# Expert outputs keep their features in the partitions; GpSimd applies the token weights

**Trace summary.** The page is one execution under the profiler, slowest core; times in us unless marked ns, Lnnn a source line. Parts: engine busy times, 40 slices in busy tenths (PEclk is TensorE's granted clock), DMA queues, the critical chain, the costliest instruction groups (busy, mean ns, idle before and its releaser), DMA issues.

```text
span 842.3 us, 18286 instructions
## 1 busy us (share of the span) xinstructions
PE 770.3 (91%) x6640; PEld 689.3 (82%) x6640; DVE 516.6 (61%) x1449; ACT 285.3 (34%) x725; POOL 94.5 (11%) x135
## 2 busy tenths in 40 slices
PE   2777989999999989899999999999999998989995
PEld 2554888898888878899787888899888897889995
DVE  3993688446666478736666468844666658863321
ACT  0111576421111367522111157732111146742210
POOL 9984000010000000001000000001000000000000
PEclk8995999999999999999999999999999999999998
DMA  9984200003534400001435220000253030000000
GB/s 179 169 178 77 76 1 2 2 1 57 77 58 71 103 1 2 1 1 39 58 68 65 60 76 1 2 2 20 39 75 58 2 95 0 2 1 1 20 20 19
DMA packets 123121, 37.46 MB, mean 44 GB/s; under 512 B 118512, under 2 KB 118752, under 8 KB 123024
## 3 DMA queue, kind: packets, MB, share of 16 engines
q1 hardware_dynamic: 116512, 25.58, 19.0%
q0 software_dynamic: 3344, 10.23, 3.9%
q10 hardware_dynamic: 3168, 0.39, 0.5%
HBM read 25.17 MB, written 4.72 MB: 35 GB/s over the span
## 4 chain that ended last, share of the span: by engine, by line
PE 73%; DVE 11%; issue 6%; ACT 5%; DMA 2%; SPq 2%; DVEq 0%; POOL 0%; ACTq 0%; POOLq 0%
PE psum L1035 18%; PE psum L1048 17%; PE psum L928 6%; PE psum L895 4%; PE psum L897 4%; PE psum L977 4%; PE psum L931 3%; PE psum L965 3%; PE psum L1008 3%; PE psum L872 2%; DVE x_all L604 2%; DMA ld<-in_k_dram 2%; PE psum L852 2%; PE psum L907 2%; DVE nm L725 2%
## 5 line engine op out<-in xcount | busy, mean ns | idle before, releaser
L1035 PE MATMUL psum<-qk,w 128*128 128x256 f32 x1296 | 184.2, 286 | 0.0
L1048 PE MATMUL psum<-w,qk 128*128 128x384 f32 x864 | 179.5, 344 | 0.2
L1035 PEld LDWEIGHTS psum<-qk,w 128*128 128x128 f32 x1296 | 168.6, 188 | 2.6 <-issue 1.2
L1048 PEld LDWEIGHTS psum<-w,qk 128*128 128x128 f32 x864 | 145.0, 188 | 3.6 <-issue 2.3
L786 DVE SCALAR_TENSOR_TENSOR qk<-psum,qk 128x256 fp32r<-128x256 f32 x144 | 60.9, 423 | 139.6 <-ACT qk L564 138.2
L564 ACT ACTIVATE qk<-psum 128x256 fp32r<-128x256 f32 x144 | 55.2, 383 | 251.3 <-PE psum L1035 251.3
L491 ACT ACTIVATE x_all<-psum 128x512 fp32r<-128x512 f32 (+3 forms) x152 | 65.8, 455 | 134.5 <-PE psum L897 110.0
L604 DVE TENSOR_TENSOR x_all<-psum,x_all 128x512 fp32r<-128x512 f32 (+3 forms) x152 | 75.5, 510 | 37.4 <-ACT x_all L491 35.5
L604 DVE TENSOR_TENSOR qk<-psum,qk 64x384 fp32r<-64x384 f32 (+1 forms) x88 | 48.9, 556 | 41.5 <-ACT qk L491 40.4
L526 ACT ACTIVATE fs<-psum,nm 128x640 f32<-128x640 f32 (+2 forms) x96 | 60.9, 635 | 25.3 <-DVE nm L725 24.4
L965 PE MATMUL psum<-ident,fs 128*128 128x128 f32 x336 | 54.5, 279 | 10.9 <-DVE x_all L604 6.0
(11 more groups left out here) (113 smaller groups left out, 1061.0 us busy)
## 6 DMA issues: line engine op xcount, KB each, us to landing
q_swap<-qk SPq DMA_DIRECT2D x32, 192.0 KB, 3.3
ld<-in_alpha_dram SPq DMA_DIRECT2D x24, 192.0 KB, 3.3
ld<-in_q_dram SPq DMA_DIRECT2D x24, 192.0 KB, 4.2
ld<-in_k_dram SPq DMA_DIRECT2D x24, 192.0 KB, 4.5
stage<-in_moe_w_ch_dram POOLq DMA_DIRECT2D x12, 384.0 KB, 4.8
out_dram<-x_wide POOLq DMA_DIRECT2D x24, 192.0 KB, 2.4
ldv<-in_v_dram SPq DMA_DIRECT2D x22, 96.0 KB, 4.3
ldv<-in_v_dram SPq DMA_DIRECT2D x22, 64.0 KB, 3.5
```

The lines of the kernel that those rows point to most:

```text
L1035: ins = mm(bank(B_UP[m % 2], MT), w1[:, wa, kt, f * P:(f + 1) * P], xnt[:, xa, kt, c0:c0 + MT], start=kt == 0 and wa == xa == HI, stop=kt ...
L1048: ins = mm(bank(B_ACC[t], DM), hid(m)[:, ha, t * P:(t + 1) * P], w2[:, wa, f, :], start=f == 0 and ha == wa == HI, stop=f == FT - 1 and wa ...
```

**Timings so far.**

- median of 3 runs: 841.92 us
- profiled execution, its own time: 843.98 us
- its span: 842.3 us
- TensorE busy: 770.3 us (91%)
- VectorE busy: 516.6 us (61%)
- ScalarE busy: 285.3 us (34%)
- GpSimd busy: 94.5 us (11%)
- mean granted TensorE clock: 0.981
- chain that ended last: TensorE 73%, VectorE 11%, issue 6%, ScalarE 5%

**Task.**

```python
for e in range(E):                                  # E = 4, Hd = 64
    q, k, v = x @ wq[e], x @ wk[e], x @ wv[e]
    scores = scale * (q @ k.transpose(0, 2, 1))     # causal mask
    a = softmax(scores)
    ye = a @ v @ wo[e]
    for kk in range(K):                             # K = 2
        mask = topk[:, :, kk] == e
        out += mask[..., None] * w[:, :, kk:kk + 1] * ye
...
xn = (x - mu) / np.sqrt(var + 1e-06) * g_ln
ch = np.maximum(xn @ w_ch1, 0.0) @ w_ch2            # 384 -> 1536 -> 384
return x + ch
```

**Modification.** The two parts of v lie so that for even experts the sum's rows are 0 to 63 and for odd experts 64 to 127, and two experts (a pair of units) share one tile `osum`: ScalarE copies one half of a unit's result to it, VectorE adds the other from PSUM. GpSimd spreads one over the row sum times the token weight over 64 columns (`weigh`), TensorE transposes that, ScalarE copies it out (`share`), and GpSimd multiplies it into `osum` and splits the product into the two parts of `ont`. "back" and "turn_on" are gone, "join" is new, the lists of norm steps are shorter, and GpSimd follows the lists of steps too. Buffers are laid out anew.

```diff
+    PAIRS = EP * NU
+    OR = 3
...
-        return ([[("turn_on", a)], []] + more + [[("wo", a)], [("stats", a)], [("turn_on", z)], [("xn", a)]] + more
-                + [[("wo", z)], [("turn_xn", a)], [("stats", z)], []] + more + [[("xn", z)], [("turn_xn", z)]])
+        return ([[("wo", a)], []] + more + [[("stats", a)], [("wo", z)], [("xn", a)]] + more
+                + [[("stats", z)], [("turn_xn", a)], []] + more + [[("xn", z)], [("turn_xn", z)]])
...
-            MIXTURE.append(("back", n // 2 - 1))
+            MIXTURE.append(("join", n // 2 - 1))
...
-        vh = sb("vh", [P, NC, E, 2, HD], fp32r)
-
-        fs = sb("fs", [P, 7 * 512])
+
...
-        on = fs[:, 0:1536].rearrange("p (n c) -> p n c", n=NC)
-        xn = fs[:, 4 * E * HD:4 * E * HD + DM]
-        px = [fs[:, 1536 + T * r:1536 + T * (r + 1)] for r in range(2)]
-        ot = [fs[:, 3072 + 256 * r:3328 + 256 * r] for r in range(2)]
-        ont = sb("ont", [P, 2, EP * P], fp32r)
+
+        ont = sb("ont", [P, OR, 2, MT], fp32r)
+        px = sb("px", [P, 2, T])
+        osum = sb("osum", [P, 2, MT])
+        share = sb("share", [P, MT])
+        xn = sb("xn", [P, DM])
...
+            def mixture(step, n, b):
+                if step == "values" and n % 2 == 1:
+
+                    q = n // 2
+                    if q == 0:
+                        pool.wait_ge(s["gate_step"], (b + 1) * GATE_STEPS)
+                    pool.wait_ge(s["rs_fix"], 2 * (b * PAIRS + q) + 2)
+                    if q > 0:
+                        pool.wait_ge(s["share_done"], b * PAIRS + q)
+                    k, c0 = q % EP, tile_at(4 * q)[1]
+                    g.tensor_tensor(weigh[:, :, :].rearrange("p c (a d) -> p c a d", a=2),
+                                    rs[:, 4 * q:4 * q + 4].rearrange("p (a c) -> p c a", a=2)
+                                    .unsqueeze(3).to_broadcast([P, 2, 2, HD]),
+                                    gw[:, c0:c0 + 2, 2 * k:2 * k + 2].unsqueeze(3).to_broadcast([P, 2, 2, HD]),
+                                    ALU.mult).then_inc(s["scl_done"], 1)
+                elif step == "join" and n % 2 == 1:
+                    q = n // 2
+                    pool.wait_ge(s["sum_done"], b * UNITS + n + 1)
+                    pool.wait_ge(s["share_out"], b * PAIRS + q + 1)
+                    if q >= OR:
+                        pool.wait_ge(s["wo_done"], b * NC + 2 * ((q - OR) // EP) + 2)
+                    g.tensor_tensor(ont[:, q % OR, HI, :], osum[:, q % 2, :], share[:, :], ALU.mult)\
+                        .then_inc(s["ont_hi"], 1)
+                    g.tensor_tensor(osum[:, q % 2, :], osum[:, q % 2, :], share[:, :], ALU.mult)\
+                        .then_inc(s["ont_mul"], 1)
+                    pool.wait_ge(s["ont_hi"], b * PAIRS + q + 1)
+                    pool.wait_ge(s["ont_mul"], b * PAIRS + q + 1)
+                    g.tensor_tensor(ont[:, q % OR, LO, :], osum[:, q % 2, :], ont[:, q % OR, HI, :].bitcast(fp32),
+                                    ALU.subtract).then_inc(s["ont_lo"], 1)
+                elif step == "stats":
+                    w, r = n, n % 2
                     pool.wait_ge(s["eps_done"], b * NC + w + 1)
-                    r = w % 2
                     if w >= 2:
                         pool.wait_ge(s["xn_done"], b * NC + w - 1)
                     g.tensor_tensor(rstd[:, r:r + 1], veps[:, r:r + 1], minus_half[:, :], ALU.pow)\
                         .then_inc(s["rstd_done"], 1)
+
...
-                        ins = copy(vh[:, x, :, HI, :],
-                                   bank(B_PROJ[n % 4], E * HD).rearrange("p (e d) -> p e d", e=E))
+                        ins = copy(v_high[:, x, :, :, :],
+                                   bank(B_PROJ[n % 4], E * HD).rearrange("p (k a d) -> p k a d", k=EP, a=2))
...
                 elif step == "values":
-                    u = n
+
+                    u, q, even = n, n // 2, n % 2 == 0
                     act.wait_ge(s["av_done"], b * UNITS + u + 1)
-                    if u >= 2:
-                        act.wait_ge(s["j_done"], b * UNITS + u - 1)
-                    copy(ot[u % 2], bank(B_AV, 2 * P)).then_inc(s["ot_done"], 1)
-                elif step == "turn_on":
-                    w = n
-                    act.wait_ge(s["onT_done"], b * NC + w + 1)
-                    if w > 0:
-                        act.wait_ge(s["wo_done"], b * NC + w)
-                    copy(ont[:, HI, :], bank(B_T, EP * P)).then_inc(s["ont_hi"], 1)
+                    if q >= 2:
+                        act.wait_ge(s["ont_lo"], b * PAIRS + q - 1)
+                    to, fr = (slice(0, HD), slice(HD, P)) if even else (slice(HD, P), slice(0, HD))
+                    copy(osum[to, q % 2, :], psum[fr, B_AV, 0:MT]).then_inc(s["half_done"], 1)
+                elif step == "join" and n % 2 == 1:
+                    q = n // 2
+                    act.wait_ge(s["share_done"], b * PAIRS + q + 1)
+                    if q > 0:
+                        act.wait_ge(s["ont_mul"], b * PAIRS + q)
+                    copy(share[:, :], bank(B_ON, MT)).then_inc(s["share_out"], 1)
...
-                        low(vh[:, x, :, LO, :], vh[:, x, :, HI, :],
-                            bank(B_PROJ[n % 4], E * HD).rearrange("p (e d) -> p e d", e=E))
+                        low(v_low[:, x, :, :, :], v_high[:, x, :, :, :],
+                            bank(B_PROJ[n % 4], E * HD).rearrange("p (k a d) -> p k a d", k=EP, a=2))
...
-                elif step == "values":
-
+                elif step == "values" and n % 2 == 1:
+
+                    q = n // 2
+                    cols = rs[:, 4 * q:4 * q + 4]
+                    dve.wait_ge(s["exp_done"], b * TILES + 4 * q + 4)
+                    vec.tensor_scalar_add(cols, cols, 1e-9).then_inc(s["rs_fix"], 1)
+                    dve.wait_ge(s["rs_fix"], 2 * (b * PAIRS + q) + 1)
+                    vec.reciprocal(cols, cols).then_inc(s["rs_fix"], 1)
+                elif step == "join":
                     u = n
-                    cols = rs[:, 2 * u:2 * u + 2]
-                    dve.wait_ge(s["exp_done"], b * TILES + 2 * u + 2)
-                    vec.tensor_scalar_add(cols, cols, 1e-9).then_inc(s["rs_fix"], 1)
-                    dve.wait_ge(s["rs_fix"], 2 * (b * UNITS + u) + 1)
-                    vec.reciprocal(cols, cols).then_inc(s["rs_fix"], 1)
-                elif step == "back":
-                    u = n
-                    if u == 0:
-                        dve.wait_ge(s["gate_step"], (b + 1) * GATE_STEPS)
-                    dve.wait_ge(s["rs_fix"], 2 * (b * UNITS + u) + 2)
-                    dve.wait_ge(s["j_done"], b * UNITS + u + 1)
-                    for sl in range(2):
-                        e, i = tile_at(2 * u + sl)
-                        ins = vec.tensor_scalar(on[:, i, e * HD:(e + 1) * HD], psum[:, B_ON, sl * HD:(sl + 1) * HD],
-                                                rs[:, 2 * u + sl:2 * u + sl + 1], gw[:, i, e:e + 1],
-                                                ALU.mult, ALU.mult)
-                    ins.then_inc(s["on_done"], 1)
-                elif step == "turn_on":
-                    dve.wait_ge(s["ont_hi"], b * NC + n + 1)
-                    low(ont[:, LO, :], ont[:, HI, :], bank(B_T, EP * P)).then_inc(s["ont_lo"], 1)
+                    rows = slice(HD * (u % 2), HD * (u % 2) + HD)
+                    dve.wait_ge(s["half_done"], b * UNITS + u + 1)
+                    vec.tensor_tensor(osum[rows, u // 2 % 2, :], psum[rows, B_AV, 0:MT], osum[rows, u // 2 % 2, :],
+                                      ALU.add).then_inc(s["sum_done"], 1)
...
                     if u > 0:
-                        pe.wait_ge(s["ot_done"], b * UNITS + u)
+                        pe.wait_ge(s["sum_done"], b * UNITS + u)
                     for j in range(last_j + 1):
                         lo_col = P if j == last_j else 0
                         for a in (HI, LO):
-                            ins = mm(psum[:, B_AV, lo_col:2 * P], vh[:, j, e, :, :].rearrange("p a d -> p (a d)"),
+                            ins = mm(psum[:, B_AV, lo_col:2 * P], vh[:, j, e // 2, 2 * (e % 2):2 * (e % 2) + 2, :].rearrange("p a d -> p (a d)"),
                                      probs_t[:, u % 2, a, j, lo_col:2 * P],
                                      start=j == 0 and a == HI, stop=j == last_j and a == LO)
                     ins.then_inc(s["av_done"], 1)
-                elif step == "back":
-                    u = n
-                    pe.wait_ge(s["ot_done"], b * UNITS + u + 1)
-                    if u > 0:
-                        pe.wait_ge(s["on_done"], b * UNITS + u)
+                elif step == "join" and n % 2 == 1:
+
+                    q = n // 2
+                    pe.wait_ge(s["scl_done"], b * PAIRS + q + 1)
+                    if q > 0:
+                        pe.wait_ge(s["share_out"], b * PAIRS + q)
                     for sl in range(2):
```

(97 more changed lines are left out.)

**Effect.** Run time went up by 3.8%.

The kernel after takes 874.36 us (median; 870.02 to 875.2), against 841.25 us before on the same chip: 1.0383 times as long, 95% interval 1.0349 to 1.0418. The forecast was 828 us.

What follows compares the result with a forecast made beforehand. Where the change acts, the prediction took no engine as full, the chain alternating between TensorE and VectorE with ScalarE copies. Saving 18 us, less 4 us of projection waits, it forecast 828 us, range 816 to 840.

Steps and rivals of the forecast that it cites:

- TensorE must wait twice a batch, some 0.5 us each: Before the output projection, GpSimd's three operations in a row (1.9 us) make TensorE wait: 4 us lost in all.
- One unit's four records hold the chain for 0.39 us; 48 units make 18.7 us: In the mixture, removing the matmuls that join and turn an expert's output halves frees 18.7 us of TensorE.
- the forecast 18 us: Net saving in the mixture and following norm steps, 4.5 us a batch, after allowing for overlapping TensorE and VectorE savings.
- VectorE's saving: Scaling, `ont` split and half the row-sum work go, 48 adds come: net 26 us less, 6.5 us a batch.
- Contention between GpSimd and VectorE: A busy GpSimd may slow VectorE beside it; not in the rows, some microseconds held in the range's upper end.
- The way to slower that was named: GpSimd serving in order delays VectorE and TensorE 2 us more at 24 pairs, 48 us, about 870 us; slower 0.14.

**Why the prediction was wrong.**

The change made the kernel 3.8% slower (841.25 to 874.36 us), where a fall to 828 us was forecast. The main cause is that two new results now hold up TensorE in its fixed order of steps. The larger one is GpSimd's: three operations in a row, 2.54 us from VectorE's add to the output projection. The smaller one is VectorE's: the PSUM bank of the values comes free only with its add. With the projection one slot later the kernel took 849.11 us, with the add ahead of VectorE's split 865.02 us, with both 838.43 us, so the two together are the whole loss.

- **"TensorE must wait twice a batch, some 0.5 us each": mis-sized.** The place was right, but the eight waits were 11.7 us, 1.5 us each, and they cost about 22 us: with a single GpSimd product in place of the three operations, and all else in its place, the kernel took 852.15 us and these waits were 0.8 us. The estimate took GpSimd's row for 1.9 us, and left 0.5 us of it uncovered, without rows for what covers the rest. The row took 2.54 us (operations of 0.73 to 0.75 us, not 0.62), and what stands between in TensorE's order covered little of it: the values of the next unit wait for the very add at which GpSimd's row begins, so only their 0.68 us ran beside it, and TensorE stood for 1.82 us. The Trainium skill, page "GPSIMD Engine Reference", section "Engine selection", calls GpSimd about two times slower than VectorE for elementwise operations with two inputs; the trace has 730 ns for GpSimd's split beside the 424 ns of VectorE's split of the same 256 columns before, 1.7 times.

- **What a stall costs besides its own length was left out.** The next scores stand behind the projection, so that VectorE runs dry: VectorE's waits for scores rose from 7.0 to 49.9 us, and moving the projection one slot later, and nothing else, took 10.7 us off the waits of the values for the add. TensorE's clock fell too: in the 15 us from 330 us on it was busy for 10.49 us, and in the next 15 us the granted clock was 0.78, part of them at 1.2 GHz. Six projection matmuls took 2.29 us at one such place and 1.25 us elsewhere. With the single GpSimd product the same matmuls were busy 8.5 us less, at a mean granted clock of 0.985 instead of 0.971. The Trainium skill, "TensorE: Matmul & The Clock Gate", Part 1, names 1.2 and 2.4 GHz as the clock's idle and busy states and has the choice follow how busy TensorE has been recently; the trace agrees, with 1.00 in the tile stage before and 0.78 as the mean of the 15 us after the idle stretch.

- **That the values wait for VectorE's add was not in the sum at all.** Before, ScalarE's copy to SBUF gave the bank back; after, the add does, and it stands in VectorE's order behind the split of a whole tile. These waits were 28.4 us in 30 places. That a release behind the split can cost as much as this was shown in the kernel before: with one wait more, for VectorE's scaling behind the split, and nothing of the change, it took 867.43 us instead of 840.3. That wait also stands behind the joining matmuls, so it is no measure of the add. In the kernel after, the add ahead of the split saved only 9 us, since 17.9 us came back as waits for the split itself; with the projection moved as well it saved 11 us.

- **"One unit's four records hold the chain for 0.39 us; 48 units make 18.7 us": wrong step.** These matmuls, which join the two halves, were one of the two savings behind the forecast 18 us. Without them, and with the waits for them moved to the operations beside them, the kernel before took 840.23 us, 0.9984 times as long (0.9963 to 1.0005). They filled time in which TensorE would have waited for VectorE's split of the probabilities: its busy time fell by 16.6 us, and its two waits for the split rose by 15.0 us. The chain that ended last passed through them, but a chain with a parallel branch nearly as long gives nothing back when one of its pieces goes.

- **VectorE's saving: right as a sum of groups, worth little.** The scaling (28.2 us) and the split of `ont` (10.2 us) went, the row-sum work fell from 15.5 to 8.1 us, and the add came with 20.0 us: 25.8 us less, where 26 were forecast. VectorE's busy time, in which operations that overlap count once, fell by only 14.8 us (516.6 to 501.8). And TensorE had shown no wait for the scaling that went, but waited 28.4 us for the add that came. The work was less, and its place worse.

- **Contention between GpSimd and VectorE was not the cause.** VectorE's split of 512 columns, which reads PSUM, took 691 ns beside 688 before, the row maxima of 768 columns 955 beside 954 ns, with GpSimd busy 160.9 us instead of 94.5. With both orders mended the kernel did all of GpSimd's work (161.9 us) in 838.43 us.

- **The way to slower that was named** (GpSimd in order, 2 us at each of 24 pairs, 870 us) gave nearly the measured time, but by a sum that does not hold: TensorE waited for `ont` at 8 places, not 24, and the rest came from the add, the empty pipeline and the clock.

How the 33 us divide between the two causes is not a fixed split: moving the projection saved 25 us alone and 27 us once the add was first, the add 9 and 11 us. With both mended there is still no gain: TensorE is busy 17.3 us less than in the kernel before (753.0 and 770.3 us), but its waits for the split are 21.0 us there (11.6 before), and 8.3 us are spent on GpSimd's results. No run takes these waits away, so that they are what ate the gain is not shown.

**What to carry to other kernels.**

A saving on the critical chain counts only up to the next branch: before pricing an instruction by its piece of the chain, look at what the engine would wait for if it were gone. When a change moves the release of a buffer to another engine, look up where the releasing instruction stands in that engine's order, and behind what. Work that goes to a slower idle engine needs independent work in the consumer's order to cover its whole row, and work that waits for the same event covers only its own length (0.68 of 2.54 us here).

**What was not expected of the hardware.**

GpSimd's two-input operations on 256 columns took 730 to 747 ns; a third of the 1.87 us for 768 columns would be 622 ns. A single product without the other two behind it took as long (738 ns), while the operation that spreads the weights, on as many columns but with two small inputs read again and again, took 639 ns; what makes the difference is open. Three in a row with their hand-overs took 2.54 us. TensorE's granted clock was lower in every one of the four tile stages (0.97, 0.92, 0.97 and 0.92 as means; 1.00 in every window of the stage before); the longest of its waits for another engine in these stages was 1.8 us:

```profile
97.00:158.00 61.00, 46.42 (x311) 40.84 (x312) 42.14 (x109) 37.11 (x104) 14.33 (x21) 0.97 0.00 1
302.00:364.00 62.00, 47.78 (x307) 42.26 (x308) 42.32 (x110) 37.47 (x104) 14.24 (x21) 0.92 0.00 1
510.00:571.00 61.00, 46.42 (x312) 40.80 (x313) 42.15 (x109) 37.05 (x104) 14.32 (x21) 0.97 0.00 1
714.00:777.00 63.00, 48.65 (x314) 43.60 (x313) 42.22 (x109) 37.24 (x105) 15.54 (x23) 0.92 0.00 1
```
